# ScalarE's copies of turned gate rows placed directly behind its exponentials of a tile, in an attention, mixture-of-experts and Fourier-mixer kernel

## The diff under test

In ScalarE's loop over the tiles, the call of `gate_rows` moves from behind the copies for the next pair (`stage`, `block_mean_rows`) to ahead of them. In tiles 1 to 3 of pair 4 it now stands ahead of `stage` pieces 0 to 2 of pair 5, in tiles 4 and 5 ahead of `block_mean_rows`. In tile 0 of pair 5 and in pair 7 nothing stood between, so the order there is as before. No operation is added, removed or resized.

```diff
                         last = act.activation(probs[:, t % 3, a, 0:KW], masked[:, t % 3, a, :], ACT.Exp, scale=-1.0,
                                               bias=neg_max[:, slot + a:slot + a + 1])
                     last.then_inc(probs_ok, 1)
+                    if isinstance(i, int) and (i, t) in GATE_COPY:
+                        gate_rows(GATE_COPY[i, t])
 
                     if 1 <= t < 4 and not last_pair:
                         stage(i + 1, 1 - par, t - 1)
                     if t >= ST - 2 and not last_pair:
                         block_mean_rows(i + 1, 1 - par, t - ST + 2)
                     if isinstance(i, int):
-                        if (i, t) in GATE_COPY:
-                            gate_rows(GATE_COPY[i, t])
                         if (i, t) == (HP + 1, 2):
                             exponentials(0)
```

## The program it belongs to

```python
# q, k, v: (2, 8, 768, 64) float32
# attention: a window of 31 keys around each query, and 24 block summaries (max of 32 keys, mean of 32 values)
scores_l_m = np.where(mask_l, scale * q @ k.T, -1e9)
scores_s = scale * q @ k_max.T + np.log(32)
a = softmax(concatenate([scores_l_m, scores_s]))
x = a @ concatenate([v, v_mean])                 # (2, 768, 512)
# experts: one of 8 for each token; a token can keep the expert of the one before it
logits, gate = x @ w_gate, sigmoid(x @ w_local)
e = argmax(logits[b, s]) if s == 0 or gate[b, s] < 0.5 else prev_e
y[b, s] = softmax(logits[b, s])[e] * (relu(x[b, s] @ w1[e]) @ w2[e])
# mixer
u = y + real(fft(fft(y, axis=1), axis=2))
out = u + relu(layernorm(u) @ w_ch1) @ w_ch2     # (768 x 2) x 512 -> 2048 -> 512
```

## The kernel as it stood

| what | value |
|---|---|
| time, median of 3 runs | 593.73 us (592.37 to 595.6) |
| profiled execution, its own time | 596.45 us |
| span of the profiled execution | 594.2 us |
| TensorE (PE) busy, share of the span | 566.6 us, 95% |
| ScalarE (ACT) busy, share of the span | 241.8 us, 41% |
| VectorE (DVE) busy, share of the span | 333.0 us, 56% |
| PE's share of the chain that ended last | 87% |
| granted clock of PE, mean | 0.989 |

### Its profile

One profiled execution on the slowest core, in us unless ns is written; L12 is line 12 of the kernel. 1 busy time (PEld: TensorE's weight loads), 2 busy tenths in 40 slices (PEclk: granted clock), 3 DMA queues, 4 the chain that ended last, 5 costly groups with the idle time before them and its releaser, 6 DMA issues.

```text
span 594.2 us, 10243 instructions
## 1 busy us (share of the span) xinstructions
PE 566.6 (95%) x3096; PEld 466.6 (79%) x3097; DVE 333.0 (56%) x931; ACT 241.8 (41%) x456; POOL 122.5 (21%) x135
## 2 busy tenths in 40 slices
PE   3799998999999999999999999999999999999997
PEld 2677977878878888888668888888888888888886
DVE  3878689668872684532677745554533434533333
ACT  3578766545322472321227333334333333332331
POOL 5666645303710001000100422004100000200000
PEclk9999999869999999999999999999999999999999
DMA  8979843893556553821125500000100000100001
GB/s 155 186 157 197 165 94 111 298 376 117 206 185 242 178 177 104 302 99 35 58 85 213 213 1 0 1 0 1 71 2 0 2 1 0 72 0 1 0 1 71
DMA packets 62103, 61.98 MB, mean 104 GB/s; under 512 B 45488, under 2 KB 45744, under 8 KB 61040
## 3 DMA queue, kind: packets, MB, share of 16 engines
q1 hardware_dynamic: 57328, 47.79, 28.7%
q0 software_dynamic: 3440, 11.32, 5.0%
q10 hardware_dynamic: 1296, 2.38, 1.3%
HBM read 48.58 MB, written 12.89 MB: 103 GB/s over the span
## 4 chain that ended last, share of the span: by engine, by line
PE 87%; DVE 6%; issue 2%; ACT 2%; DMA 2%; DVEq 0%; SPq 0%; ACTq 0%; POOL 0%; POOLq 0%
PE bank L2197 22%; PE bank L2184 22%; PE bank L1988 12%; PE bank L2015 11%; PE bank L1849 3%; PE bank L1822 2%; PE bank L1892 2%; PE bank L1874 2%; PE bank L1858 2%; PE bank L2000 1%; PE bank L1884 1%; PE bank L1976 1%; PE bank L2135 1%; DVE parts L1499 1%; PE bank L2091 1%
## 5 line engine op out<-in xcount | busy, mean ns | idle before, releaser
L2184 PE MATMUL bank<-parts 128*128 128x512 f32 x576 | 139.7, 392 | 0.4 <-DVE parts L1499 0.4
L2197 PE MATMUL bank<-parts 128*128 128x512 f32 x576 | 138.2, 389 | 0.0
L2197 PEld LDWEIGHTS bank<-parts 128*128 128x128 f32 x576 | 108.2, 188 | 22.4
L2184 PEld LDWEIGHTS bank<-parts 128*128 128x128 f32 x576 | 107.4, 188 | 22.7 <-issue 0.6
L1499 DVE TENSOR_TENSOR parts<-arena,parts 128x512 fp32r<-128x512 f32 (+1 forms) x108 | 78.2, 755 | 76.8 <-ACT parts L953 75.1
L1988 PE MATMUL bank<-parts 128*128 128x512 f32 x312 | 77.8, 406 | 1.1 <-DVE parts L1499 1.1
L2015 PE MATMUL bank<-parts 128*128 128x512 f32 x312 | 77.0, 398 | 0.8 <-DVE parts L1499 0.8
L1988 PEld LDWEIGHTS bank<-parts 128*128 128x128 f32 x312 | 59.6, 195 | 13.7 <-issue 1.6
L2015 PEld LDWEIGHTS bank<-parts 128*128 128x128 f32 x312 | 57.0, 188 | 12.3 <-DVE parts L1499 1.3
L953 ACT ACTIVATE parts<-arena 128x512 fp32r<-128x512 f32 x48 | 30.2, 630 | 82.9 <-PE bank L2197 82.9
L1792 DVE SCALAR_TENSOR_TENSOR parts<-bank,parts 128x512 fp32r<-128x512 f32 x48 | 33.2, 691 | 46.8 <-ACT parts L990 46.7
(11 more groups left out here) (247 smaller groups left out, 664.7 us busy)
## 6 DMA issues: line engine op xcount, KB each, us to landing
mid<-in_moe_w SPq DMA_DIRECT2D x16, 512.0 KB, 5.9
arena<-in_moe_w SPq DMA_DIRECT2D x16, 512.0 KB, 6.3
arena<-in_moe_w_ch SPq DMA_DIRECT2D x2, 2048.0 KB, 7.8
arena<-in_moe_w_ch SPq DMA_DIRECT2D x4, 1024.0 KB, 9.1
arena<-in_k SPq DMA_DIRECT2D x16, 192.0 KB, 3.3
arena<-in_q SPq DMA_DIRECT2D x16, 192.0 KB, 4.1
mid<-in_v SPq DMA_DIRECT2D x16, 192.0 KB
x_all<-folded_y SPq DMA_DIRECT2D x6, 512.0 KB, 6.4
```

The source lines that it names most:

```text
L2184: last = pe.matmul(bank[2 + f % 2][:, 0:GN], w[:, f % 2, r], x[:, par, c, :], start=(c == 0 and w is m1_hi and x is cT_hi), stop=(c == DC ...
L2197: last = pe.matmul(bank[4 + t][:, :], x[:, f % 2, r], w[:, f % 2, :], start=(f == 0 and x is g_hi and w is m2_hi), stop=(f == MC - 1 and w ...
```

## On the chip

| | before | after |
|---|---|---|
| time, median of 7 runs each | 594.92 us | 598.07 us |
| profiled execution, span | 594.2 us | 597.2 us |
| mean granted clock of the profiled execution | 0.989 | 0.982 |
| TensorE busy | 566.6 us | 569.5 us |
| ScalarE idle until a gate turn ended, ahead of L797 | 8.4 us, 9 times | 12.8 us, 12 times |

The account below looks back on a forecast made before the run. The prediction took TensorE to bound the kernel in pair 4; 0.65 us (tile 1) plus 1.18 (tile 2) made 1.8, added to 593.7 for 595.5 us, range 593.4 to 597.4.

Parts of the forecast that it names:

- the base: Whole kernel: the starting time of 593.7 us to which the predicted delay of 1.8 us was added.
- the logits gain nothing: Pair 4: ScalarE already idled ahead of nine of twelve gate copies, 8.4 us, so earlier queue places bring nothing.
- The sum of the delay: Pair 4, TensorE's staging: piece 1 0.65 us later in tile 1, piece 2 another 1.18 in tile 2; sum 1.8.
- the slack claimed there: Tiles 3 to 5 of pair 4: no TensorE staging in tile 3; exponentials, pair 5's keys, block means keep slack.
- nothing but the 1.8 us of delay reaches the end: Behind pair 4: TensorE has hardly any idle time, so 1.8 us should reach the end, giving 595.5 us.
- for none: Return to 593.7 us: slack in pair 6's table work or the expert weights' arrival would absorb the delay.
- The strongest way to slower: Late piece 2 copies hold tile 4's exponentials, pair 5's first scores: 1.5 to 2 us more, 597.3; slower over 0.5%: 0.17.

Follow-up runs that it names:

- a kernel without a delay: The changed kernel with TensorE turning pair 4's gate rows ahead of the tile's logits and values: 596.02 us against 596.08 for the kernel before, ratio 1.0007.

## Afterwards

### Why the prediction was wrong: the delay was sized right, the base and the clock were not

The main cause of the slower kernel is a wait that moved. ScalarE works its queue in order, and the copy of the gate rows was put ahead of the staging copies although its input was not there yet. ScalarE then sat idle for up to 2.01 us ahead of it, the staging copies came late, and TensorE, which bounds the attention stage there, got holes of 0.61 and 0.95 us. The attention stage of pair 4 took 18.12 us instead of 16.31, and the kernel 598.07 us instead of 594.92.

- **That the logits gain nothing was right.** The idle time before the gate copies rose from 8.4 us in 9 of 12 to 12.8 us in 12 of 12: every copy waits for its turn now. Counted from TensorE's piece 0, tile 1's gate copy began 0.07 us sooner (1.07 us instead of 1.14) and tile 2's 0.64 us later (4.73 instead of 4.09).
- **The sum of the delay, 0.65 us for tile 1 and 1.18 for tile 2, was right.** Measured together it was 1.81 us, and with the gate copy ahead in one tile alone 0.65 and 1.12 us. With it ahead in tiles 3 to 5 alone pair 4 took 16.32 us, so the slack claimed there exists. That it is the wait which costs in tile 2 is shown by the kernels in which TensorE turns the gate rows earlier: from piece 1 on, pair 4 took 13.46 us with the gate copies ahead of the staging copies and 13.46 and 13.47 us with them behind, while with the turns where they were it took 15.82 and 14.67. In tile 1 the moved wait is 0.43 us and the gate copy's own run, also put ahead, 0.50.
- **The base failed.** It is the first of two steps that did. The predicted 595.5 us was 593.7 plus 1.8. The 593.7 was the median of three runs, and with four more the same kernel has 594.92: 1.2 of the 2.6 us by which the forecast missed 598.07. Of runs that spread over 3 us, three are too few for a forecast in absolute time to tenths.
- **The step that nothing but the 1.8 us of delay reaches the end failed in size.** It rested on TensorE having hardly any idle time behind pair 4. The delay did arrive: at equal clock, so with the effect of the mean clock taken out by a line through all executions, the changed kernel is 1.7 us slower (standard error 0.3). But the difference of the medians is 3.15 us and that by the ratio 2.9, and the prediction had no term for TensorE's clock. The profiled execution of the changed kernel had a second stretch at the lower level, 6.8 us between 101 and 109 us, which cost 0.88 us. Over all executions compared the mean clock is 0.9854 for it and 0.9885 for the kernel before, and at 2.54 us for each 0.01 that is an estimate of 0.8 us. So about 1.7 to 1.8 us of queue and 0.8 of clock make 2.5 to 2.6 us, within the measured interval of 1.6 to 4.3. Base and clock together are 2.0 of the 2.6 us of the miss; the other 0.6 stays open, and the interval of the measured difference reaches 1.3 us to either side.
- **The range allowed for more delay in pair 4 and for none, but not for the clock.** The strongest way to slower that was named, late exponentials and first scores behind the late copies of piece 2, was not seen: with the gate copy ahead in tiles 3 to 5 alone the kernel is 0.1 us faster at equal clock (standard error 0.3).

Whether the clock's share comes from the delay or from the gate copies was tested with a kernel that keeps the old order. With 16 extra transposes in pair 4, so with a busy TensorE and no added hole, the kernel took 599.78 us against 596.08, and 7 of 11 executions had a mean clock of 0.984 or less, against 13 of 83 for the kernel before and 7 of 14 for the changed one. So a delay is enough for it, as far as counts can say; a kernel without a delay (pair 4 took 16.04 us) had 4 of 12. Why one execution has the second stretch and the next one not stays open: four of the first six executions compared of the changed kernel had 0.991 (597.05 to 598.07 us) and two 0.982 (599.33 and 599.38). TensorE's holes alone don't decide it. The longest one ahead of the second stretch is there in the kernel before too, where the clock stayed at 1.00. Before and after:

```profile
98.63 0.67 PE L1849 MATMUL bank<-arena 128*128 128x118 f32 x4 [1.04 <-POOL arena L600]
...
100.08 0.67 PE L1849 MATMUL bank<-arena 128*128 128x118 f32 x4 [1.03 <-POOL arena L600]
```

The Trainium skill, "TensorE: Matmul & The Clock Gate", section "Part 1: The HAM clock gate (the "warmup" mystery)", says that the clock follows how busy TensorE has been and that the place of a change at a kernel's start varies from run to run. The mean clocks of the kernel before, from 0.979 to 1.000 in the same program, agree in that executions differ; at which place they do no run of it shows, since it was profiled once.

Another 0.6 us of the two profiled executions' difference is not explained by a run here: the delay was 2.33 us at the first gate turn of pair 7, 2.53 at 280 us (280.59 against 278.06), 2.91 early in the mixer's two layers (331.36 against 328.45) and 2.95 at TensorE's last group of matmuls (588.34 against 585.39).

### What to carry to other kernels

Before a queue entry is moved forward, look at what ends the idle time ahead of it: if it already waits for its input, moving it up gains nothing, and everything it passes inherits the wait. Here the right move was on the other side: with TensorE turning the gate rows of pair 4 ahead of its logits and values, in ScalarE's old order, pair 4 took 15.00 us instead of 16.31 and the kernel 595.36 us against 597.09 (ratio 0.9972, 0.9951 to 0.9994); an earlier comparison of the same kernel was not clear of noise (595.21 against 596.08, 0.9966 to 1.0013). And give a forecast of a microsecond or two a range for the clock: executions of one unchanged kernel spread over 0.979 to 1.000 in mean clock, which at 2.54 us for each 0.01 is 5 us.

### What was not expected of the hardware

- With ScalarE kept busy ahead of one staging copy, one hole of 1.82 us in TensorE's work, in a stage where it is otherwise busy, was followed in the profiled execution by some 17 us at the lower clock level, which cost 6.9 us there, and all six executions had a mean clock of 0.969 to 0.972: 10.4 us more by the medians, for a delay of about 2 us. A hole of 0.78 us at the same place was not followed by it in the profiled execution, and three of twelve executions had a mean clock below 0.972.
- What a stretch at the lower level costs depends on where it falls: 6.9 us for 17 us in pair 4, which TensorE bounds, and 0.88 us for 6.8 us between pairs 6 and 7, where VectorE is busy for 7.15 of 8 us.
- The clock also fell at about 114 us in the kernel before, where the profile shows TensorE busy without a hole (5.00 of 5.00 us from 109 to 114), in the logits and gate turns of the last pair, and stayed low for 13.7 us. In one execution of the kernel with the gate copy ahead in tile 1 alone it did not fall there at all; its span was 590.6 us at a mean clock of 0.999.
- The queries' transfer for the next pair lands late in some executions: TensorE waited 0.53, 0.75 and 0.88 us for it in pair 4 in three of twelve profiled executions, and not at all there in the kernel before.
